# Attention values formed already turned on TensorE's column halves, with GpSimd spreading the row reciprocals and splitting the result

## Chip, core and metric

The kernel runs on one core of one Trainium2 chip. The metric is the device time of one execution in microseconds. The kernel before was timed in three runs: median 666.83 us, from 664.37 to 668.33 us. The profiled execution took 667.52 us, and its span from the first to the last instruction is 665.8 us, so 1.7 us lie outside the span.

## What is computed

Three parts follow one another: windowed attention with a few global keys, a dense two-layer block, and a block with eight experts of which each token takes one.

```python
def _attn_ref(q, k, v, n_global, n_local):      # batch 2, 8 heads, 768 tokens, head size 64, fp32
    scores = scale * np.matmul(q, k.transpose(0, 1, 3, 2))
    ...                                         # keep: 96 local keys or 8 global ones, distance bias
    scores = scores - np.max(scores, axis=-1, keepdims=True)
    a = np.exp(scores)
    a = a / (np.sum(a, axis=-1, keepdims=True) + 1e-09)
    return np.matmul(a, v)
# x = attention output as (1536, 512)
# x = leaky(x @ w_in) @ w_out                    # 512 -> 2048 -> 512
# out = gate * (relu(x @ w1[e]) @ w2[e])         # 8 experts, 512 -> 1024 -> 512
```

The dense block wants the attention result x with its 512 features on the partitions and the tokens along the row, and as two parts: `x_hl` holds a high part (rounded to fp32r) and a low part (what is left of x after the high part is taken off).

## The kernel before

**Pairs and blocks.** The attention works on 8 pairs n (two heads i of one batch, whose 2 x 64 features fill the 128 partitions). A pair has six tiles t of 128 queries. They are taken two at a time, in BLOCKS = 3 blocks per pair, u = 0, 1, 2, with the tiles (2u+1, 2u); blocks are numbered b = 3n + u, from 0 to 23. A query tile needs a window of 256 keys (`k_win`, tile 0 only 128). `par` and `bp` are the halves of the double buffers. The engines run through the pairs with `over_pairs` (L291): the first pair written out, six in a hardware loop, the last written out. VectorE's eight pairs are all written out.

**Order on TensorE** (`pair`, L1061). In block b, TensorE forms the scores of b (L1039, one matmul for each head on its 64 rows), the values of block b-2 (`values`, L1047 to L1059, probabilities stationary, values moving, 64 columns), turns the probabilities of b-1 (`turn_p`, L1042, helper line L1009), and in u = 0 and 1 turns k and q of the next pair (`turn_in`, L1021): fill k_ = 0 in u = 0, fills 1 and 2 in u = 1. In u = 2 it also turns the finished rows of the pair before (`turn_x_in`, L1029). Each fill takes one of two PSUM banks TB and is freed by `turned_out`. There is one PSUM buffer SB for the scores, so the scores of b wait for VectorE's pass over those of b-1 (`m_ready`, L1067). A matmul on fp32 operands appears as two instructions in the profile, a turn as one.

**VectorE** (L756): the biased scores and their minimum (L767) for block b, then `normalise` (L745) for b-2 with its sums, reciprocals and one product into `att2` (L748, L749, L751), then the copies of the fills (L728, L730), and in u = 2 the low part of x (`turned_x`, L738, L742).

**ScalarE** (L427): it copies the turned probabilities of b-1 out of PSUM (`evacuate`, L415), one head before and one head between the exponentials of b (L438), and in u = 2 it writes the high part of x out of the turned bank (L424).

**GpSimd** (L592): once per pair, it makes `k_win`, one instruction for the global keys (L599) and five copies (L602). It waits for `turned_out` at 5n + 2 (L594), which is the fill 1 of that pair, the last that holds parts of k. It does nothing else in this stage.

**SyncE** loads k and q of pair n+2 after `turned_in` tells that those of pair n were turned (L349), and v after `pv_ready`.

After the last pair VectorE signals `attention_done` (L794), on which TensorE, ScalarE and GpSimd wait before the dense block. There GpSimd first makes small tables (L611 to L616), then the low parts of the weights (L622), and TensorE's first matmul (L1122) waits for those.

Of the kernel before, what the change touches and what calls it, by code (L numbers as in the profile page):

```python
# [20 lines left out]
def bass_attention_moe_kernel(nc: bass.Bass, q, k, v, n_global, n_local, w_in, w_out, alpha,  # L21
# [36 lines left out]
    with ExitStack() as ctx:  # L58
# [108 lines left out]
        att2 = sb("att2", [P, 2, QT, P], stack=fa)  # L167
# [48 lines left out]
        x_high = sem("x_high")  # L216
        qk_turned = sem("qk_turned")
# [81 lines left out]
        def x_fill(n, k_):  # L299

            return 5 * n + 6 + k_ - (0 if not isinstance(n, int) or n < NP - 1 else 3 if n == NP - 1 else 6)

# [21 lines left out]
        def _(sp):  # L324
# [78 lines left out]
        def _(act):  # L403
# [7 lines left out]
            with act.If(windowed(act) == 1):  # L411
# [9 lines left out]
                def turned_x(n, k_, f, fpar):  # L421

                    act.wait_ge(turned_in, f + 1)
                    act.copy(x_part(n, False)[:, 512 * k_:min(S, 512 * k_ + 512)], TB[fpar][:, 0:min(512, S - 512 * k_)]  # L424
                             ).then_inc(x_high, 1)

                def pair(n, par, first=False, last=False):  # L427
                    for u in range(BLOCKS):
                        b, bp = BLOCKS * n + u, (par + u) % 2
                        if not first or u:  # L430
                            evacuate(b - 1, (u - 1) % BLOCKS, 1 - bp, 0)
                        for i in range(2):
                            act.wait_ge(m_ready, 2 * b + i + 1)
                            if i and (not first or u):
                                evacuate(b - 1, (u - 1) % BLOCKS, 1 - bp, 1)
                            for a, t in enumerate(TILES(u)):
                                w = WIN if t else P
                                act.activation(p_sc[:, bp, i, a, 0:w], t_sc[:, bp, i, a, 0:w], ACT.Exp,  # L438
                                               bias=neg_m[:, bp, 2 * i + a:2 * i + a + 1], scale=-1.0,
                                               accum_out=sums[:, u, 2 * i + a:2 * i + a + 1]).then_inc(e_ready, 1)  # L440
                        if first and u < 2:
                            biases(2 + 3 * u, 5 + 3 * u)
                        if u == 2 and not first:
                            for k_ in range(2):
                                turned_x(n - 1, k_, x_fill(n, k_), (par + k_) % 2 if not last else x_fill(n, k_) % 2)
# [6 lines left out]
                for k_ in range(2):  # L452
                    turned_x(NP - 1, k_, x_fill(NP, k_), x_fill(NP, k_) % 2)
# [108 lines left out]
        def _(pool):  # L562
# [28 lines left out]
            with pool.If(windowed(pool) == 1):  # L591
                def pair(n, par, first=False, last=False):  # L592

                    pool.wait_ge(turned_out, 4 if first else 5 * n + 2)  # L594
                    if not isinstance(n, int) or n >= 2:
                        pool.wait_ge(s_ready, BLOCKS * n - BLOCKS)
                    glob = k_T[:, par:par + 1, 0:GL].broadcast_to([P, QT - 1, GL])
                    one = ones_gl[:].unsqueeze(1).broadcast_to([P, QT - 1, GL])
                    pool.tensor_tensor(k_win[:, par, :, 0:GL], glob, one, ALU.mult).then_inc(k_win_ready, 1)  # L599
                    for t in range(1, QT):  # L600
# [65 lines left out]
        def _(dve):  # L666
# [14 lines left out]
            for n_, (signal, free) in enumerate(((hT_ready, 2), (hT_used, 2), (x2_copied, 2), (att_ready, 1),  # L681
                                                 (x2_stored, 16), (turned_out, 2), (att_done, 2),
                                                 (e_low, KC), (yrow_free, 1), (y_copied, 1), (logits_ready, 1))):
# [36 lines left out]
            with dve.If(windowed(dve) == 1):  # L720
# [17 lines left out]
                def turned_x(n, k_, xn, fpar):  # L738
                    part = lambda low: x_part(n, low)[:, 512 * k_:min(S, 512 * k_ + 512)]

                    dve.wait_ge(x_high, xn)
                    tt(part(True), TB[fpar][:, 0:min(512, S - 512 * k_)], part(False).bitcast(F32), ALU.subtract  # L742
                       ).then_inc(turned_out, 1)

                def normalise(b, u, bp, par):  # L745
# [3 lines left out]
                    link(dve.reciprocal(rsum[:, u], rsum[:, u]))  # L749
                    dve.wait_ge(pv_ready, b + 1)  # L750
                    tt(att2[:, par, 2 * u:2 * u + 2].rearrange("p a (i d) -> p i a d", i=2),  # L751
                       OB[bp][:, 0:4 * DH].rearrange("p (i a d) -> p i a d", i=2, a=2),
                       rsum[:, u].rearrange("p (i a) -> p i a", i=2).unsqueeze(3).broadcast_to([P, 2, 2, DH]), ALU.mult
                       ).then_inc(att_done, 1)

                def pair(n, par, first=False, last=False):  # L756
                    for u in range(BLOCKS):
# [13 lines left out]
                        if u == 2:  # L771
                            normalise(b - 2, 0, bp, par)
                        elif not first:
                            normalise(b - 2, u + 1, bp, 1 - par)
                        if u < 2 and not last:
                            for k_ in ((0,), (1, 2))[u]:
                                turned_qk(5 * n + 3 + k_, k_, 1 - par, (par + 1 + k_) % 2)
                        if u == 2 and first:
                            dve.memset(credit[:, 12:13], 0.0).then_inc(turned_in, 2)
                            dve.memset(credit[:, 14:15], 0.0).then_inc(turned_out, 2)  # L780
                        if u == 2 and not first:
                            for k_ in range(2):
                                turned_x(n - 1, k_, 2 * n - 1 + k_, (par + k_) % 2 if not last else x_fill(n, k_) % 2)
# [5 lines left out]
                for b in (BLOCKS * NP - 2, BLOCKS * NP - 1):  # L789
                    normalise(b, b % BLOCKS, b % 2, 1)  # L790
                for k_ in range(2):
                    turned_x(NP - 1, k_, 2 * NP - 1 + k_, x_fill(NP, k_) % 2)
                dve.wait_ge(turned_out, x_fill(NP, 1) + 3)
                dve.memset(credit[:, 13:14], 0.0).then_inc(attention_done, 1)  # L794
# [211 lines left out]
        def _(pe):  # L1006
# [13 lines left out]
            with pe.If(windowed(pe) == 1):  # L1020
# [8 lines left out]
                def turn_x_in(n, k_, f, par, fpar):  # L1029
                    pe.wait_ge(att_done, BLOCKS * n + 4 + k_)  # L1030
                    pe.wait_ge(turned_out, f + 1)
                    turn(TB[fpar], [att2[:, par, t ^ 1] for t in range(4 * k_, min(QT, 4 * k_ + 4))], turned_in)

# [13 lines left out]
                def values(b, u, bp, par):  # L1047
                    pe.wait_ge(att_done, b + 1)
                    for i in range(2):
                        pe.wait_ge(eT_ready, 2 * b + i + 1)  # L1050
                        for a, t in enumerate(TILES(u)):
                            dst = OB[bp][:, (2 * i + a) * DH:(2 * i + a + 1) * DH]
                            lhs = [p_T[:, bp, i, a * WIN + c * P:a * WIN + c * P + P] for c in range(2)]
                            if t:
                                pe.matmul(dst, lhs[0], v_win[:, par, t - 1, i], start=True, stop=False)  # L1055
                                last_ = pe.matmul(dst, lhs[1], v_raw[:, par, t, i], start=False, stop=True)  # L1056
                            else:
                                last_ = pe.matmul(dst, lhs[0], v_raw[:, par, 0, i], start=True, stop=True)
                    last_.then_inc(pv_ready, 1)  # L1059

                def pair(n, par, first=False, last=False):  # L1061
                    pe.wait_ge(turned_out, 5 if first else 5 * n + 3)
                    for u in range(BLOCKS):
# [12 lines left out]
                        if u < 2 and not last:  # L1076
                            for k_ in ((0,), (1, 2))[u]:
                                turn_in(5 * n + 3 + k_, k_, n + 1, 1 - par, (par + 1 + k_) % 2)
                        if u == 2 and not first:
                            for k_ in range(2):  # L1080
                                turn_x_in(n - 1, k_, x_fill(n, k_), 1 - par, (par + k_) % 2 if not last else x_fill(n, k_) % 2)
# [10 lines left out]
                turn_x_in(NP - 1, 0, x_fill(NP, 0), 1, x_fill(NP, 0) % 2)  # L1092
                values(END - 1, BLOCKS - 1, (END - 1) % 2, 1)
                turn_x_in(NP - 1, 1, x_fill(NP, 1), 1, x_fill(NP, 1) % 2)
# [194 lines left out]
```

## Time and profile before

| What | Value |
|---|---|
| median of three runs | 666.83 us |
| profiled execution | 667.52 us, span 665.8 us |
| TensorE busy | 618.5 us (93%) |
| VectorE busy | 330.5 us (50%) |
| ScalarE busy | 188.9 us (28%) |
| GpSimd busy | 118.2 us (18%) |
| mean granted TensorE clock | 0.962 |
| attention stage, first scores to `attention_done` | 18.2 us to 130.5 us |

PE is TensorE's matmuls, PEld its weight loads, DVE VectorE, ACT ScalarE, POOL GpSimd, SP SyncE. Shares are of the whole span, and the change touches only the attention stage, about a sixth of it. So the stage's own rows count: how long one pair takes, what each engine does in it, and which wait ends last. PEclk is the clock that TensorE was granted, 1.00 being 2.4 GHz and 0.50 being 1.2 GHz.

### The profile page before, as it was taken

What the parts mean: (1) busy time and instruction counts of PE and PEld (TensorE: products, weight loads), DVE (VectorE), ACT (ScalarE), POOL (GpSimd) and SP (SyncE); (2) the same over time, 40 slices, a digit from 0 to 9 for tenths busy, and PEclk for the clock granted to TensorE, in tenths of its full rate; (3) what the DMA queues carried; (4) which work ended last, traced back from release to release, by engine and by line L of the source; (5) the groups of instructions that cost most, each with busy time, mean ns of one, the idle gap of its engine ahead of it and who ended that gap; (6) DMA issues with size and microseconds to landing.
All of it is one profiled execution on the core that took longest, in us unless ns stands there. A gap on an engine that the chain in (4) does not pass through costs nothing.

```text
span 665.8 us, 10779 instructions
## 1 busy us (share of the span) xinstructions
PE 618.5 (93%) x3344; PEld 524.2 (79%) x3345; DVE 330.5 (50%) x793; ACT 188.9 (28%) x430; POOL 118.2 (18%) x157
## 2 busy tenths in 40 slices
PE   6899999689999999999999989957999999999994
PEld 3588887588898999899988978756777777777773
DVE  5666666378654355444554496453521227722211
ACT  1677677644101000000001220103412226522121
POOL 3111111199500000000000262001111111211110
PEclk8999999989999999999999998957999999999998
DMA  9545654066201000160001000107811015311010
GB/s 126 107 92 115 136 113 108 2 188 184 72 1 48 1 1 0 49 252 0 0 0 47 0 0 0 47 0 254 303 43 47 32 47 185 115 35 47 32 47 13
DMA packets 76522, 48.07 MB, mean 72 GB/s; under 512 B 54735, under 2 KB 62927, under 8 KB 76496
## 3 DMA queue, kind: packets, MB, share of 16 engines
q1 hardware_dynamic: 69728, 40.38, 22.2%
q0 software_dynamic: 2480, 7.34, 3.3%
q10 hardware_dynamic: 4288, 0.04, 0.4%
q8 instruction: 12, 0.20, 0.1%
q14 instruction: 14, 0.11, 0.1%
HBM read 41.46 MB, written 7.08 MB: 73 GB/s over the span
## 4 chain that ended last, share of the span: by engine, by line
PE 77%; DVE 9%; ACT 4%; issue 4%; DMA 3%; DVEq 1%; SPq 1%; POOL 0%; ACTq 0%; POOLq 0%
PE wide L1122 11%; PE wide L1124 10%; PE wide L1123 10%; PE bank L1122 10%; PE bank L1124 10%; PE bank L1123 9%; PE wide L1009 7%; PE wide L1039 3%; ACT p_sc L438 2%; PE bank L1055 2%; PE wide L1171 2%; PE bank L1056 2%; DVE h_l L843 2%; DMA q_raw<-in_q 1%; DVE t_sc L767 1%
## 5 line engine op out<-in xcount | busy, mean ns | idle before, releaser
L840 DVE TENSOR_SCALAR h_act<-bank,alpha_sb 128x384 f32<-128x384 f32 x64 | 39.5, 617 | 116.8 <-PE bank L1124 116.8
L1122 PE MATMUL bank<-x_hl,wts 128*128 (+1 forms) x256 | 89.1, 348 | 3.4 <-POOL wts L622 3.4
L1124 PE MATMUL bank<-x_hl,wts 128*128 (+1 forms) x256 | 87.1, 340 | 0.0
L1123 PE MATMUL bank<-x_hl,wts 128*128 (+1 forms) x256 | 87.1, 340 | 0.0
L1122 PE MATMUL wide<-wts,h_h 128*128 128x512 f32 x192 | 76.4, 398 | 5.9 <-DVE h_l L843 5.9
L1124 PE MATMUL wide<-wts,h_l 128*128 128x512 f32 x192 | 76.4, 398 | 0.0
L1123 PE MATMUL wide<-wts,h_h 128*128 128x512 f32 x192 | 76.1, 397 | 0.0
L635 POOL TENSOR_TENSOR wts<-stage,wts 128x1024 fp32r<-128x1024 f32 x8 | 20.0, 2526 | 208.4 <-ACT wts L506 208.4
L1122 PE MATMUL wide<-wts,hg_h 128*128 x120 | 51.3, 428 | 5.4 <-DVE hg_l L979 5.4
L843 DVE TENSOR_TENSOR h_l<-h_act,h_h 128x384 fp32r<-128x384 f32 x64 | 52.7, 823 | 2.2
L979 DVE TENSOR_TENSOR hg_l<-wide,hg_h 128x512 fp32r<-128x512 f32 x30 | 20.7, 691 | 66.5 <-ACT hg_h L533 50.8
L1122 PEld LDWEIGHTS bank<-x_hl,wts 128*128 128x128 f32 x256 | 49.1, 192 | 5.3 <-issue 3.6
L1122 PE MATMUL bank<-wts,xg_h 128*128 x120 | 50.5, 421 | 1.7 <-DVE xg_l L967 1.7
L1123 PEld LDWEIGHTS bank<-x_hl,wts 128*128 128x128 f32 x256 | 49.0, 191 | 1.7
L1124 PEld LDWEIGHTS bank<-x_hl,wts 128*128 128x128 f32 x256 | 48.9, 191 | 0.0
L1122 PEld LDWEIGHTS wide<-wts,h_h 128*128 128x128 f32 x192 | 36.2, 188 | 15.7 <-DVE h_l L843 6.6
L438 ACT ACTIVATE p_sc<-t_sc,neg_m 128x256 f32<-128x256 f32 x96 | 46.3, 485 | 6.2 <-DVE neg_m L767 6.0
L1124 PE MATMUL bank<-wts,xg_l 128*128 x120 | 47.6, 397 | 0.0
L1123 PE MATMUL bank<-wts,xg_h 128*128 x120 | 47.4, 395 | 0.0
L1124 PE MATMUL wide<-wts,hg_l 128*128 x120 | 47.2, 393 | 0.0
L1123 PE MATMUL wide<-wts,hg_h 128*128 x120 | 46.9, 391 | 0.0
L622 POOL TENSOR_TENSOR wts<-ring,wts 128x512 fp32r<-128x512 f32 x32 | 43.9, 1409 | 0.6 <-ACT wts L476 0.6
(188 smaller groups left out, 1054.0 us busy)
## 6 DMA issues: line engine op xcount, KB each, us to landing
stage<-in_moe_w SPq DMA_DIRECT2D x32, 512.0 KB, 7.0
ring<-in_moe_w_in SPq DMA_DIRECT2D x16, 256.0 KB, 2.8
ring<-in_moe_w_out SPq DMA_DIRECT2D x16, 256.0 KB, 2.8
k_raw<-in_k SPq DMA_DIRECT2D x16, 192.0 KB, 3.5
q_raw<-in_q SPq DMA_DIRECT2D x16, 192.0 KB, 3.9
v_raw<-in_v SPq DMA_DIRECT2D x16, 192.0 KB, 2.9
x_scratch<-x2row SPq DMA_DIRECT2D x4, 768.0 KB, 3.6
v_win<-in_v SPq DMA_DIRECT2D x16, 120.0 KB, 2.8
```

What stands on the lines that cost most here:

```text
L438: act.activation(p_sc[:, bp, i, a, 0:w], t_sc[:, bp, i, a, 0:w], ACT.Exp, bias=neg_m[:, bp, 2 * i + a:2 * i + a + 1], scale=-1.0, accum_ou ...
L622: pool.tensor_tensor(mlp_w(j // 2, m + 1), ring[:, j % RING], mlp_w(j // 2, m).bitcast(F32), ALU.subtract).then_inc(w_low, 1)
L635: pool.tensor_tensor(exp_w(0, kc, 1), stage[:, kc].rearrange("p (m f) -> p m f", m=2), exp_w(0, kc, 0).bitcast(F32), ALU.subtract).then_in ...
L840: link(ts(h, banks[j % 2][:, 0:GW], 0.0, alpha_sb[:, j:j + 1], ALU.min, ALU.mult))
L843: tt(h_l[:, j % 2], h, h_h[:, j % 2].bitcast(F32), ALU.subtract).then_inc(hT_ready, 1)
L979: tt(part(hg_l), wide[0][:, u * 512:(u + 1) * 512], part(hg_h).bitcast(F32), ALU.subtract).then_inc(hg_low, 1)
L1009: last = pe.transpose(dst[:, i * P:(i + 1) * P], src, ident[:])
L1039: last_ = pe.matmul(SB[:, i, a], q_T[half, par, t * P:(t + 1) * P], keys, start=True, stop=True)
L1055: pe.matmul(dst, lhs[0], v_win[:, par, t - 1, i], start=True, stop=False)
L1122: pe.matmul(acc, lhs[0], rhs[0], start=start, stop=False)
L1123: pe.matmul(acc, lhs[0], rhs[1], start=False, stop=False)
L1124: return pe.matmul(acc, lhs[1], rhs[0], start=False, stop=stop)
```

## The change

The values of a block are formed with the value rows stationary (64 columns) and the turned probabilities moving (128 columns), so that the product comes out turned: head 0 on partitions 0 to 63, head 1 on 64 to 127. The row factors have to be turned too: VectorE makes the reciprocals one block earlier (`row_sums`), GpSimd spreads them to 128x256 (`spread`), TensorE turns them with two turns per block into the same bank OB. ScalarE copies the product to `o_T` (`result`), VectorE multiplies it with the factors in PSUM into `xf` (`normalise`), and GpSimd makes the high and the low part of x (`halves`). The turns of x, ScalarE's and VectorE's work on them (`turn_x_in`, `turned_x`) and `att2` are gone, and there are three fills per pair in place of five. GpSimd's `k_win` work for the next pair is taken forward and cut in two, and `attention_done` comes from GpSimd.

```diff
@@ sync
-                    sp.wait_ge(turned_in, 5 * n + 1 if n else 3)
+                    sp.wait_ge(turned_in, 3 * n + 3)
@@ scalar
-                def turned_x(n, k_, f, fpar):
...
+                def result(b, bp):
+                    act.wait_ge(pv_ready, b + 1)
+                    act.copy(o_T[:, bp], OB[bp][:, 0:WIN]).then_inc(o_copied, 1)
                 def pair(n, par, first=False, last=False):
                     for u in range(BLOCKS):
                         b, bp = BLOCKS * n + u, (par + u) % 2
+                        if not first or u == 2:
+                            result(b - 2, bp)
                         if not first or u:
                             evacuate(b - 1, (u - 1) % BLOCKS, 1 - bp, 0)
...
+                result(BLOCKS * NP - 2, (BLOCKS * NP - 2) % 2)
                 for i in range(2):
                     evacuate(BLOCKS * NP - 1, BLOCKS - 1, (BLOCKS * NP - 1) % 2, i)
+                result(BLOCKS * NP - 1, (BLOCKS * NP - 1) % 2)
@@ gpsimd
+                def windows(n, par, t0, t1):
+                    if t0 == 0:
+                        pool.wait_ge(turned_out, 3 * n + 4)
+                        if not isinstance(n, int) or n >= 2:
+                            pool.wait_ge(s_ready, BLOCKS * n - BLOCKS)
...
+                        pool.tensor_tensor(k_win[:, par, :, 0:GL], glob, one, ALU.mult).then_inc(k_win_ready, 1)
+                    for t in range(max(t0, 1), t1):
                         pool.tensor_copy(k_win[:, par, t - 1, GL:WIN], k_T[:, par, t * P - P + GL:t * P + P]
                                          ).then_inc(k_win_ready, 1)
+                def halves(n, u, xp):
+                    part = lambda low_: x_part(n, low_)[:, WIN * u:WIN * u + WIN]
+                    pool.wait_ge(att_done, BLOCKS * n + u + 3)
+                    pool.tensor_copy(part(False), xf[:, xp]).then_inc(x_high, 1)
+                    pool.wait_ge(x_high, BLOCKS * n + u + 1)
+                    pool.tensor_tensor(part(True), xf[:, xp], part(False).bitcast(F32), ALU.subtract).then_inc(x_low, 1)
+                def spread(b, u, bp):
+                    pool.wait_ge(rs_ready, b + 1)
+                    pool.tensor_tensor(r_row[:, bp], rsum[:, u].rearrange("p (i a) -> p a i", i=2).unsqueeze(3
+                                       ).broadcast_to([P, 2, 2, DH]), ones_gl[:, 0:1].unsqueeze(1).unsqueeze(1
+                                       ).broadcast_to([P, 2, 2, DH]), ALU.mult).then_inc(r_spread, 1)
+                def pair(n, par, first=False, last=False):
+                    if first:
+                        windows(0, 0, 0, QT)
+                    for u, (t0, t1) in enumerate(((0, 4), (4, QT), (QT, QT))):
+                        if not first or u:
+                            spread(BLOCKS * n + u - 1, (u - 1) % BLOCKS, (par + u + 1) % 2)
+                        if not last:
+                            windows(n + 1, 1 - par, t0, t1)
+                        if u == 2:
+                            halves(n, 0, par)
+                        elif not first:
+                            halves(n - 1, u + 1, (1 - par + u + 1) % 2)
                 over_pairs(pool, pair)
+                spread(BLOCKS * NP - 1, BLOCKS - 1, (BLOCKS * NP - 1) % 2)
+                for u in range(1, BLOCKS):
+                    halves(NP - 1, u, (NP - 1 + u) % 2)
+                pool.wait_ge(x_low, BLOCKS * NP + 2)
+                pool.memset(pool_mark[:, 0:1], 0.0).then_inc(attention_done, 1)
@@ vector
-                def normalise(b, u, bp, par):
+                def row_sums(b, u):
                     dve.wait_ge(e_ready, 4 * b + 4)
                     link(ts(rsum[:, u], sums[:, u], 1e-9, None, ALU.add))
-                    link(dve.reciprocal(rsum[:, u], rsum[:, u]))
-                    dve.wait_ge(pv_ready, b + 1)
...
+                    dve.reciprocal(rsum[:, u], rsum[:, u]).then_inc(rs_ready, 1)
+                def normalise(b, bp):
+                    dve.wait_ge(o_copied, b + 1)
+                    dve.wait_ge(x_low, b + 1)
+                    tt(xf[:, bp], OB[bp][:, WIN:2 * WIN], o_T[:, bp], ALU.mult).then_inc(att_done, 1)
...
-                        if u == 2:
-                            normalise(b - 2, 0, bp, par)
-                        elif not first:
-                            normalise(b - 2, u + 1, bp, 1 - par)
+                        if b >= 1:
+                            row_sums(b - 1, (u - 1) % BLOCKS)
+                        if b >= 2:
+                            normalise(b - 2, bp)
@@ tensor
                 def values(b, u, bp, par):
                     pe.wait_ge(att_done, b + 1)
+                    pe.wait_ge(r_spread, b + 1)
+                    for a, t in enumerate(TILES(u)):
+                        pe.transpose(OB[bp][:, WIN + t % 2 * P:WIN + t % 2 * P + P],
+                                     r_row[:, bp, a].rearrange("p i d -> p (i d)"), ident[:])
                     for i in range(2):
                         pe.wait_ge(eT_ready, 2 * b + i + 1)
...
+                    for a, t in enumerate(TILES(u)):
+                        for c in range(2 if t else 1):
+                            for i in range(2):
+                                vals = v_win[:, par, t - 1, i] if t and c == 0 else v_raw[:, par, t, i]
+                                last_ = pe.matmul(OB[bp][i * DH:i * DH + DH, t % 2 * P:t % 2 * P + P], vals,
+                                                  p_T[:, bp, i, a * WIN + c * P:a * WIN + c * P + P],
+                                                  start=c == 0, stop=c == 1 or not t)
                     last_.then_inc(pv_ready, 1)
...
-                        if u == 2 and not first:
-                            for k_ in range(2):
-                                turn_x_in(n - 1, k_, x_fill(n, k_), 1 - par, (par + k_) % 2 if not last else x_fill(n, k_) % 2)
```

## Rows read from the trace of the kernel before

**Rows 1.** Busy time by engine in stretches; PEclk follows POOL; the second is one pair.
```profile
core 0: us, PE busy (x) PEld busy (x) DVE busy (x) ACT busy (x) POOL busy (x), PEclk, DMA share, GB/s
69.13:82.48 13.35, 12.99 (x109) 11.29 (x109) 8.97 (x39) 9.54 (x34) 2.10 (x6) 1.00 0.53 113
109.17:117.60 8.43, 7.54 (x63) 6.51 (x62) 4.96 (x24) 5.89 (x22) 0.00 (x0) 1.00 0.28 91
```
**Rows 2.** Timeline of TensorE in one pair: start, us, line, xcount [idle before].
```profile
60.52 1.14 PE L1039 MATMUL wide<-k_win,q_T 64*128 64x256 f32 x8 [0.36 <-DVE neg_m L767]
...
63.42 0.83 PE L1009 MATMUL wide<-ident,p_sc 128*128 128x128 f32 x6
...
64.09 0.38 PE L1009 MATMUL wide<-ident,k_raw 128*128 128x128 f32 x2
...
64.31 0.82 PE L1009 MATMUL wide<-ident,q_raw 128*128 128x128 f32 x6
...
65.05 1.14 PE L1039 MATMUL wide<-k_win,q_T 64*128 64x256 f32 x8
...
66.12 0.43 PE L1055 MATMUL bank<-v_win,p_T 128*128 128x64 f32 x2
...
66.39 0.39 PE L1056 MATMUL bank<-v_raw,p_T 128*128 128x64 f32 x2
...
67.51 1.04 PE L1009 MATMUL wide<-ident,p_sc 128*128 128x128 f32 x8
...
68.39 0.82 PE L1009 MATMUL wide<-ident,att 128*128 128x128 f32 x6
```
**Rows 3.** The same timeline, VectorE and GpSimd after the second fill.
```profile
64.72 0.42 DVE L728 TENSOR_SCALAR k_T<-wide 128x256 f32<-128x256 f32 x1 [0.60 <-PE wide L1009]
...
65.07 1.01 DVE L730 TENSOR_SCALAR q_T<-wide 128x256 f32<-128x256 f32 x2
...
65.66 0.52 POOL L599 TENSOR_TENSOR k_win<-k_T,ones_gl 128x160 f32<-128x160 f32 x1 [11.25 <-DVE q_T L730]
...
66.12 1.64 POOL L602 COPY k_win<-k_T 128x224 f32<-128x224 f32 x5
```
**Rows 4.** Groups by line and shape, 20 to 200 us, of GpSimd: busy, mean ns.
```profile
L622 POOL TENSOR_TENSOR wts<-ring,wts 128x512 fp32r<-128x512 f32 x32 | 43.9, 1409 | 0.6 <-ACT wts L476 0.6
L602 POOL COPY k_win<-k_T 128x224 f32<-128x224 f32 x35 | 11.4, 375 | 0.0
```
**Rows 5.** Timeline, ScalarE in a block, and in u = 2.
```profile
69.63 0.57 ACT L415 COPY p_T<-wide 128x512 f32<-128x512 f32 x1
...
70.09 0.51 ACT L438 ACTIVATE p_sc<-t_sc,neg_m 128x256 f32<-128x256 f32 x1
...
70.60 0.50 ACT L438 ACTIVATE p_sc<-t_sc,neg_m 128x256 f32<-128x256 f32 x1
...
71.09 0.84 ACT L424 CAST x_hl<-wide 128x512 f32 x2
...
71.69 1.02 DVE L742 TENSOR_TENSOR x_hl<-wide,x_hl 128x512 fp32r<-128x512 f32 x2 [3.23 <-ACT x_hl L424]
```
**Rows 6.** Timeline of the end of the stage.
```profile
117.65 1.14 PE L1039 MATMUL wide<-k_win,q_T 64*128 64x256 f32 x8
...
130.46 0.06 DVE L794 MEMSET credit<- 128x1 f32 x1
```
**Rows 7.** Timeline of TensorE, its longest idle spell inside the stage.
```profile
29.52 0.70 PE L1039 MATMUL wide<-k_win,q_T 64*128 64x256 f32 x4 [2.44 <-DVE neg_m L767]
```
**Rows 8.** Timeline of TensorE about 400 us.
```profile
399.58 0.50 PE L1122 MATMUL wide<-wts,h_h 128*128 128x512 f32 x1 [1.80 <-DVE h_l L843]
```
**Rows 9.** Busy time in stretches as rows 1; PEclk is the figure after POOL.
```profile
18.00:29.50 11.50, 8.25 (x63) 6.35 (x62) 6.67 (x32) 8.85 (x28) 2.10 (x6) 1.00 0.68 128
...
397.00:400.40 3.40, 1.60 (x9) 1.14 (x8) 3.37 (x3) 0.03 (x1) 3.40 (x2) 1.00 0.00 0
400.40:403.80 3.40, 3.40 (x10) 2.84 (x9) 3.33 (x3) 0.00 (x0) 3.40 (x2) 0.50 0.00 0
```

More of the change, by code:

```diff
@@ L166, in bass_attention_moe_kernel @@
         rsum = sb("rsum", [P, BLOCKS, 4], stack=fa)
-        att2 = sb("att2", [P, 2, QT, P], stack=fa)
+        xf = sb("xf", [P, 2, WIN], stack=fa)
+        o_T = sb("o_T", [P, 2, WIN], stack=fa)
+        r_row = sb("r_row", [P, 2, 2, 2, DH], stack=fa)
         fa.close()
@@ L216, in bass_attention_moe_kernel @@
         x_high = sem("x_high")
+        x_low = sem("x_low")
+        rs_ready = sem("rs_ready")
+        r_spread = sem("r_spread")
+        o_copied = sem("o_copied")
         qk_turned = sem("qk_turned")
@@ L297, in over_pairs @@
             body(NP - 1, 1, last=True)
-        def x_fill(n, k_):
-            return 5 * n + 6 + k_ - (0 if not isinstance(n, int) or n < NP - 1 else 3 if n == NP - 1 else 6)
         def x_part(n, low):
@@ L591, in _ @@
             with pool.If(windowed(pool) == 1):
[L592 to L600, printed above, removed]
+                def windows(n, par, t0, t1):
[3 more added lines that the diff above has]
+                            pool.wait_ge(s_ready, BLOCKS * n - BLOCKS)
+                        glob = k_T[:, par:par + 1, 0:GL].broadcast_to([P, QT - 1, GL])
+                        one = ones_gl[:].unsqueeze(1).broadcast_to([P, QT - 1, GL])
+                        pool.tensor_tensor(k_win[:, par, :, 0:GL], glob, one, ALU.mult).then_inc(k_win_ready, 1)
+                    for t in range(max(t0, 1), t1):
@@ L682, in _ @@
                                                  (x2_stored, 16), (turned_out, 2), (att_done, 2),
-                                                 (e_low, KC), (yrow_free, 1), (y_copied, 1), (logits_ready, 1))):
+                                                 (x_low, 2), (e_low, KC), (yrow_free, 1), (y_copied, 1), (logits_ready, 1))):
                 dve.memset(credit[:, n_:n_ + 1], 0.0).then_inc(signal, free)
@@ L770, in pair @@
                             last_.then_inc(m_ready, 1)
-                        if u == 2:
-                            normalise(b - 2, 0, bp, par)
-                        elif not first:
-                            normalise(b - 2, u + 1, bp, 1 - par)
+                        if b >= 1:
+                            row_sums(b - 1, (u - 1) % BLOCKS)
+                        if b >= 2:
+                            normalise(b - 2, bp)
                         if u < 2 and not last:
                             for k_ in ((0,), (1, 2))[u]:
[L777 to L783, printed above, removed]
+                                turned_qk(3 * n + 3 + k_, k_, 1 - par, (par + 1 + k_) % 2)
                 for k_ in range(3):
@@ L788, in _ @@
                     pair(n, n % 2, first=n == 0, last=n == NP - 1)
[L789 to L794, printed above, removed]
+                row_sums(BLOCKS * NP - 1, BLOCKS - 1)
+                normalise(BLOCKS * NP - 2, 0)
+                normalise(BLOCKS * NP - 1, 1)
             with dve.Else():
@@ L1027, in turn_in @@
                     turn(TB[fpar], [x.rearrange("p i d -> p (i d)") for x in tiles[4 * k_:4 * k_ + 4]], turned_in)
[L1029 to L1032, printed above, removed]
                 def scores(u, par):
@@ L1048, in values @@
                     pe.wait_ge(att_done, b + 1)
+                    pe.wait_ge(r_spread, b + 1)
+                    for a, t in enumerate(TILES(u)):
+                        pe.transpose(OB[bp][:, WIN + t % 2 * P:WIN + t % 2 * P + P],
+                                     r_row[:, bp, a].rearrange("p i d -> p (i d)"), ident[:])
                     for i in range(2):
                         pe.wait_ge(eT_ready, 2 * b + i + 1)
[L1051 to L1058, printed above, removed]
+                    for a, t in enumerate(TILES(u)):
[5 more added lines that the diff above has]
+                                                  start=c == 0, stop=c == 1 or not t)
                     last_.then_inc(pv_ready, 1)
                 def pair(n, par, first=False, last=False):
-                    pe.wait_ge(turned_out, 5 if first else 5 * n + 3)
+                    pe.wait_ge(turned_out, 3 * n + 5)
                     for u in range(BLOCKS):
@@ L1077, in pair @@
                             for k_ in ((0,), (1, 2))[u]:
-                                turn_in(5 * n + 3 + k_, k_, n + 1, 1 - par, (par + 1 + k_) % 2)
-                        if u == 2 and not first:
-                            for k_ in range(2):
-                                turn_x_in(n - 1, k_, x_fill(n, k_), 1 - par, (par + k_) % 2 if not last else x_fill(n, k_) % 2)
+                                turn_in(3 * n + 3 + k_, k_, n + 1, 1 - par, (par + 1 + k_) % 2)
                 turn_in(0, 0, 0, 0, 0)
```

17 lines of the change are left out of this document (removed).

## Prediction

> **What bounds the kernel now.** I read the view of busy time in stretches first. One pair of heads takes 13.35 us, and TensorE is busy for 12.99 of them, at full clock; VectorE has 8.97, ScalarE 9.54, GpSimd 2.10 [rows 1]. So the attention stage is TensorE's, and in the timeline it has one idle spell per pair, 0.36 us ahead of the scores of u = 1 (about 0.43 with the turn that ends before it), because VectorE is held by x [rows 2, 5]. Work is 12.92 us a pair. GpSimd's six instructions start 1.24 us after the last turn of the second fill, which is the second of the six q turns and starts at 64.42 [rows 2, 3]: the fill is copied from 64.72, and GpSimd begins at 65.66. Before, nobody is near waiting for what follows, since `k_win` is wanted only a block and a half later.
>
> **The change on TensorE, per pair.** A turn costs 0.109 us (eight take from 67.51 to 68.39) [rows 2].
> - Turns of x go, turns of the factors come: six each, 0.66 against 0.66, nothing.
> - Values. Today a block has 16 instructions (u = 1, 2) or 12 (u = 0) at 0.112 us each, from 66.39 to 67.51 ten of them [rows 2]: 1.79 + 1.79 + 1.34 = 4.92. The number of instructions stays. No row shows two column halves at work. The nearest is the scores, on two row halves: eight instructions of 256 columns take 65.05 to 66.12, 1.07 us, where one after the other they would take 8 x 2 x 0.109 = 1.74 at the pace of a 128-column turn [rows 2]. So the two heads overlap there. If column halves overlap as well, two instructions cost 0.112 and the values 2.46, a gain of 2.46; if not, the gain is 0. I take the overlap, because the rows of scores are the nearest case. The Trainium skill, TensorE: Matmul & The Clock Gate, Part 3, gives 2.38 times for three column tiles, so 79% of the full overlap; as an estimate from that page the values would cost 3.1, and the whole sum would be some 5 us higher.
> - Mode changes. Going into half-array work costs time: the last turn ends at 64.96, the scores start at 65.05, and the first score pair takes about 0.1 more than the others; going out, the first values pair takes 0.27 against 0.22 [rows 2]. I estimate 0.14 to 0.19 for a change. The factor turns and the column halves make four changes a block from two, six more a pair: 1.0 us. Bounds: 0 and 1.2.
>
> TensorE's work becomes 12.92 - 2.46 + 1.0 = 11.46 us. By this alone the kernel would gain 1.9 us a pair.
>
> **The new wait.** This decides. GpSimd is in order. In pair n it does, at u = 0: spread(3n-1), the first four `k_win` instructions of pair n+1, halves(3n-2); at u = 1: spread(3n), and so on. The `k_win` part waits for `turned_out` at 3(n+1)+4, and with the two credits that is fill 1 of pair n+1, which TensorE and VectorE make only in block u = 1. So spread(3n) stands behind work that can't begin until late in block 3n+1, and TensorE wants spread(3n) in block 3n+2, right behind the scores, at the head of values(3n). Everything behind it on TensorE waits (the turns of block 3n+1), and ScalarE stands in result(3n), with the exponentials of 3n+2 behind it.
>
> The chain, from the last turn of fill 1: VectorE's copies and the signal to GpSimd 1.24 [rows 2, 3]; the 160-wide product to its successor 0.46 and three copies at 0.32, 1.41 [rows 3]; the high part of x, one copy of 256, 0.41 (224 columns take 0.375) [rows 4]; the low part and the spread, two 256-wide products. The nearest products are 160 wide, 0.52, and 512 wide, 1.41 at the mean [rows 3, 4]; between them 256 is 0.75, and half of the wider one 0.70, which I take, bounds 0.60 and 1.0. Signals between them, TensorE's start and the loop's address registers, 0.05 each for five: about 0.25. Sum 1.24 + 1.41 + 0.41 + 1.40 + 0.25 = 4.7 us. In this time TensorE has one turn, fill 2 (0.44), a mode change 0.09 and the scores 1.07: 1.7 [rows 2]. It stands idle for 3.0 us.
>
> The rest of TensorE's circle, from values(3n) to the last turn of the next fill 1, is 11.46 - 1.7 = 9.75, and 0.5 of waiting for ScalarE: after the spell ScalarE has result(3n), two copies and both exponential pairs to catch up (0.28 + 0.47 + 1.0 + 0.47) [rows 5] before values(3n+1) may start, 0.5 us later than TensorE. Circle: 10.25 + 4.7 = 14.95 us a pair against 13.35: +1.6.
>
> **What is free.** VectorE loses turned_x (1.02 a pair [rows 5]) and otherwise keeps its work. ScalarE loses 0.84 and gains three 256-wide copies, some 0.85 [rows 5]: even. SyncE's loads of k and q are issued on the same event as now. VectorE's new wait for `x_low` asks for halves of two blocks earlier, which GpSimd has done; nothing. GpSimd goes from 2.1 to about 8 us a pair, hidden were it not for its order.
>
> **Sum.** Pair 0: the same wait comes, but the scores of block 3 wait for the biases anyway, 2.44 us [rows 7]; 0. Pair 1 has the first whole spell: its values(3) begin at 41.9 in place of 39.5, 2.4 late (its second fill ends a little earlier thanks to shorter values, then 4.7). Five more circles, pairs 2 to 6: 5 x 1.6 = 8.0. Pair 7 has no next `k_win` and no spell. From values(18), in pair 6, to the end of the stage now 24.2 us (106.2 to 130.46 [rows 6]). After: three blocks with the shorter values, then ScalarE's rhythm of copy and exponentials, then values(23), a ScalarE copy, VectorE's product, GpSimd's copy and product (1.2): laid out in the same way 21.9, so -2.3. That is 2.4 + 8.0 - 2.3 = +8.1, which against the profiled 667.5 (0.7 above the median) gives 675.6.
>
> **The clock.** At 400.4 the granted clock fell to 0.50 for 3.4 us, after a stretch of 3.4 us in which TensorE was busy for 1.60 and stood idle 1.80 at a time [rows 8, 9]. But an idle spell of 2.44 at 27.1 went by at 1.00 [rows 7, 9]. With 3.0 us idle in each of six pairs I expect the fall in most. A fall of 3.4 us costs at most 1.7, less what TensorE would have waited in it: bounds 0 and 1.7, I take 0.8 for each of the six, 4.8 in all. 680.
>
> **Rivals.**
> 1. As forecast, with the clock staying at 1.00: 675.6. Chance 0.23, since one spell of 2.44 passed unpunished.
> 2. Column halves do not overlap. Values keep 4.92 us a pair, all within the circle: 8 x 2.46 = 19.7 more, 695. For it: no row shows column halves, and both heads read the same 128 partitions; against it, the row halves. 0.12.
> 3. Other side: the spread isn't late. The point is the chain: below 3.1 us (13.35 - 10.25) the circle is shorter than today's pair. Then TensorE or ScalarE bounds with 11.5 to 12 us, the stage gains 1.5 in six or seven pairs and 2.3 at the end: 655. For it: GpSimd is idle 11 us a pair now [rows 3], and the values get cheaper. Against: 2.65 of the chain are measured already, with three instructions and their signals to come. This needs my reading of the order to be wrong. 0.10. ScalarE at 9.5 of 12 us would be near the bound then. The Trainium skill, TensorEngine Tiling (Array Packing), Performance Considerations, says the same in general: packing speeds TensorE up and not the copies out of PSUM.
> 4. The lower ends together: products 0.60, mode changes nothing, no wait for ScalarE. Circle 9.0 + 4.45 = 13.4, no change there, with small effects at both ends: 667. 0.05.
>
> **Numbers.** Forecast 680, chance 0.50. A measurement of this kernel tells 0.5%, 3.3 us, from no change. Range 669 to 692: it holds the forecast, rival 1 and their bounds, leaves out rivals 3 and 4 and most of rival 2. Faster 0.10, same 0.05, slower 0.85.
>
> **What would show it.** Right: in each of pairs 1 to 6 TensorE idle for about 3 us ahead of the turns of `r_row` in u = 2, released by GpSimd's spread; GpSimd running `k_win`, x copy, x product, spread without a gap before it; a pair of 15 to 16 us; pair 7 much shorter. Steps: values at 0.11 us for two instructions, start times of the two heads together; 256-wide products at 0.70; granted clock at 0.50 in pieces of the stage. Wrong: no idle ahead of these turns, or products of 256 in much less than 0.6 or more than 1.0, or values at 0.112 for each instruction.

## Result, and the profile after

The changed kernel takes 681.81 us (median of four runs, 676.35 to 683.40) against 667.58 for the kernel before beside it: ratio 1.0205, 95% interval 1.0134 to 1.0276. It is slower by 14 us, where 13 were forecast.

The page of the changed kernel, its head, its busy times and the granted clock in 40 slices of 17 us:

```profile
span 681.2 us, 10882 instructions
...
PE 617.9 (91%) x3344; PEld 512.7 (75%) x3345; DVE 323.3 (47%) x775; ACT 191.1 (28%) x438; POOL 159.2 (23%) x230
...
PEclk8988777789999999999999998965999999999998
```

TensorE is busy for as long as before, GpSimd for 41 us more, and the clock is at 7 and 8 tenths in the slices of the attention. What counts is one pair. Busy time in stretches of the changed kernel; each begins at the turns of `r_row` in u = 2, and the last two figures of interest are POOL busy and PEclk, as in [rows 1]:

```profile
57.51:73.37 15.86, 12.94 (x109) 9.62 (x109) 8.23 (x37) 9.80 (x33) 7.11 (x16) 0.87 0.46 95
...
73.37:90.45 17.08, 14.19 (x109) 10.57 (x109) 8.23 (x37) 9.80 (x33) 7.11 (x16) 0.80 0.42 88
```

A pair takes 15.9 to 17.1 us in place of 13.35 [rows 1], though TensorE's work at full clock fell (it is busy for 11.6 us a pair in the first experiment, whose TensorE program is the same, against 12.99). The timeline of TensorE about one block u = 2 shows where the time goes:

```profile
68.35 0.38 PE L1029 MATMUL wide<-ident,k_raw 128*128 128x128 f32 x2
68.56 0.82 PE L1029 MATMUL wide<-ident,q_raw 128*128 128x128 f32 x6
69.31 1.13 PE L1054 MATMUL wide<-k_win,q_T 64*128 64x256 f32 x8
73.37 0.66 PE L1066 MATMUL bank<-ident,r_row 128*128 128x128 f32 x2 [2.92 <-POOL r_row L617]
73.96 0.70 PE L1074 MATMUL bank<-p_T,v_win 128*64 128x128 f32 x4
74.44 1.07 PE L1074 MATMUL bank<-p_T,v_raw 128*64 128x128 f32 x8
75.44 1.97 PE L1029 MATMUL wide<-ident,p_sc 128*128 128x128 f32 x8
```

After the scores TensorE is idle for 2.92 us, and the profile names GpSimd's spread, line 617, as the one that releases it. Of TensorE's waits between 30 and 131 us, this is all but one:

```profile
PE bank L1066 <- POOL r_row L617: 17.5, 6, 3.0
PE wide L1054 <- DVE neg_m L795: 0.6, 1, 0.6
```

GpSimd in the same stretch of the timeline, which answers to [rows 3]:

```profile
69.90 0.52 POOL L600 TENSOR_TENSOR k_win<-k_T,ones_gl 128x160 f32<-128x160 f32 x1 [5.40 <-DVE q_T L764]
...
70.37 1.00 POOL L603 COPY k_win<-k_T 128x224 f32<-128x224 f32 x3
...
71.32 0.40 POOL L610 CAST x_hl<-xf 128x256 f32 x1
...
71.93 0.72 POOL L612 TENSOR_TENSOR x_hl<-xf,x_hl 128x256 f32 x1 [0.21 <-POOL x_hl L610]
...
72.61 0.61 POOL L617 TENSOR_TENSOR r_row<-rsum,ones_gl 128x256 f32<-128x256 f32 x1
```

GpSimd itself stood idle for 5.40 us, waiting for the second fill, and then did four window instructions and the parts of x before the one product that TensorE wanted. The chain from the last turn of fill 1 (the second q turn, at 68.67) to 73.37 is 1.23 for the copies of the fill, 1.42 for the windows, 0.61, 0.68 and 0.76 for the three others with their signals: 4.70 us.

The clock, again in the stretches of the changed kernel:

```profile
42.00:45.40 3.40, 3.40 (x22) 2.72 (x20) 0.42 (x1) 1.10 (x3) 2.27 (x6) 0.50 0.71 127
...
72.74:79.56 6.82, 6.19 (x31) 4.41 (x32) 0.53 (x2) 3.34 (x11) 3.87 (x8) 0.50 0.53 100
```

It fell to 1.2 GHz once about every idle spell of pairs 1 to 6, twice for 3.4 us and four times for 6.8 us. A turn at 0.50 takes twice as long: the eight `p_sc` turns from 75.44 end after 1.9 us, where those in [rows 2] take 0.88.

**Stage and rest.** The change touches the attention alone, so its price is read best from that stage. From the first scores to GpSimd's first instruction after the attention it took 112.4 us before (18.16 to 130.60) and 130.3 after (18.20 to 148.51): +17.9. From there on the profiled executions differ too, with 2.5 us less for the changed kernel: in every kernel TensorE's clock also falls for 20 to 31 us, beginning somewhere between 420 and 451 us, though the experiments' code there is that of the changed kernel. So the experiments below are told by the stage and by the time. A stage comes from one execution each, and some of these have a fall of the clock in pair 0 or early in pair 1 that others have not; the two executions of the first experiment's kernel differ by 1.7 us. So a difference of 2 us between two stages proves little.

### The profile page after: what moved, and what is told of

It reads as the page before. It is cut to its first block, busy times and chain, and to the rows that moved or that the text cites. A ratio compares the mean times of both kernels' runs of the same rounds, so it can differ in the third digit from the quotient of the medians.

```text
span 681.2 us, 10882 instructions
## 1 busy us (share of the span) xinstructions
PE 617.9 (91%) x3344; PEld 512.7 (75%) x3345; DVE 323.3 (47%) x775; ACT 191.1 (28%) x438; POOL 159.2 (23%) x230
## 4 chain that ended last, share of the span: by engine, by line
PE 78%; DVE 8%; issue 4%; DMA 3%; ACT 3%; POOL 3%; SPq 1%; DVEq 1%; POOLq 0%; ACTq 0%
PE wide L1135 11%; PE wide L1137 10%; PE wide L1136 10%; PE bank L1135 10%; PE bank L1137 9%; PE bank L1136 9%; PE wide L1029 8%; PE bank L1074 4%; PE wide L1054 3%; PE wide L1184 2%; DVE h_l L863 2%; PE bank L1066 1%; DMA q_raw<-in_q 1%; DMA stage<-in_moe_w 1%; ACT p_sc L441 1%
## 5 line engine op out<-in xcount | busy, mean ns | idle before, releaser
L999 DVE TENSOR_TENSOR hg_l<-wide,hg_h 128x512 fp32r<-128x512 f32 x30 | 20.7, 691 | 66.1 <-ACT hg_h L533 49.7
L795 DVE CUSTOM_DVE_ANT_0 t_sc<-wide,bias_t 128x256 f32<-128x256 f32 x96 | 32.9, 399 | 27.8 <-PE wide L1054 24.8
```

What stands on the lines that cost most here:

```text
L795: last_ = dve.tensor_tensor_reduce(t_sc[:, bp, i, a, 0:w], SB[:, i, a, 0:w], bias_t[:, n % HP * 2 + i, 0 if t else 1, 0:w], 1.0, BIG, ALU. ...
L999: tt(part(hg_l), wide[0][:, u * 512:(u + 1) * 512], part(hg_h).bitcast(F32), ALU.subtract).then_inc(hg_low, 1)
```

## Experiments

**1. GpSimd's order alone.**

```diff
-                    for u, (t0, t1) in enumerate(((0, 4), (4, QT), (QT, QT))):
+                    for u, (t0, t1) in enumerate(((0, 0), (0, 4), (4, QT))):
...
-                        if not last:
+                        if not last and u:
                             windows(n + 1, 1 - par, t0, t1)
```

> GpSimd's order alone is changed: in each pair the spread of the factors and the parts of x come before the window instructions of the next pair, which move one block later (u = 1 and 2). Theory (the spread stands behind window work that waits for the second fill): the idle spell of 2.9 us ahead of the turns of r_row is gone in all pairs, the clock stays at 1.00, a pair takes 11.1 to 11.8 us (TensorE's work in blocks u = 0, 1, 2 is 3.9 + 4.1 + 3.0 in the changed kernel at full clock) in place of 16.6, and the time is 650 to 656 us, faster than before and changed. Rival (ScalarE, which now takes the product before the probabilities, or the mode changes of TensorE hold the pair): the spell moves elsewhere and the time stays above 668 us.

Measured: 656.66 us, just above the expected range, ratio to the kernel before 0.9869 (0.9843 to 0.9895); stage 103.8 us. Run once more beside the seventh experiment: 656.49 us, 0.9823 (0.9784 to 0.9862), stage 105.5. The stretches of three pairs, and TensorE's waits between 30 and 110 us:

```profile
57.83:69.70 11.87, 11.60 (x110) 8.66 (x109) 8.22 (x37) 9.72 (x34) 7.17 (x15) 1.00 0.59 127
69.70:81.70 12.00, 11.61 (x110) 8.66 (x108) 8.21 (x37) 9.93 (x34) 7.18 (x15) 1.00 0.63 126
81.70:93.84 12.14, 11.61 (x110) 8.68 (x108) 8.22 (x37) 9.94 (x35) 7.17 (x15) 1.00 0.59 126
```

```profile
PE bank L1074 <- ACT p_T L417: 2.2, 8, 0.4
PE wide L1029 <- DMA q_raw<-in_q: 1.7, 2, 1.4
```

No instruction was added or taken away, and GpSimd does the same 7.2 us of work a pair. The spells are gone, and so are the falls of the clock that followed them; the second execution has one fall of 3.4 us, from 29.9 us on, behind an idle spell of 2.20 us at the scores of block 3, and a stage 1.7 us longer. The stage of the first is 26.5 us shorter than in the changed kernel. So the whole loss, and the loss of a gain of 10 us besides, lay in the place of a few lines in GpSimd's queue. A pair took 12.0 where 11.1 to 11.8 were expected; TensorE waits a little for ScalarE's copies of the probabilities and for q.

**2. The heads one after the other.**

```diff
-                    for a, t in enumerate(TILES(u)):
-                        for c in range(2 if t else 1):
-                            for i in range(2):
+                    for i in range(2):
+                        for a, t in enumerate(TILES(u)):
+                            for c in range(2 if t else 1):
```

> As the changed kernel, with the value products of head 0 all issued before those of head 1, so that following matmuls use the same column half. Theory (column halves overlap when they alternate): four instructions take 0.44 in place of 0.22 us, 2.46 us more a pair, all of it on the circle: 697 to 703 us. Rival (the two heads do not need each other's overlap, narrow weight loads alone made the values short): no change, 682.

Measured: 688.45 us, ratio 1.0364 (1.0333 to 1.0394), stage 135.4 us. Slower than the changed kernel, but by 6.6 us in time and 5.1 in the stage, not by 15 to 21. Two things were wrong in this expectation. TensorE's rows of one block:

```profile
63.73 0.44 PE L1066 MATMUL bank<-ident,r_row 128*128 128x128 f32 x2
64.10 0.43 PE L1074 MATMUL bank<-p_T,v_win 128*64 128x128 f32 x2
64.37 0.38 PE L1074 MATMUL bank<-p_T,v_raw 128*64 128x128 f32 x2
64.59 0.44 PE L1074 MATMUL bank<-p_T,v_win 128*64 128x128 f32 x4
64.81 0.44 PE L1074 MATMUL bank<-p_T,v_raw 128*64 128x128 f32 x4
65.08 0.38 PE L1074 MATMUL bank<-p_T,v_win 128*64 128x128 f32 x2
65.30 0.38 PE L1074 MATMUL bank<-p_T,v_raw 128*64 128x128 f32 x2
65.61 1.09 PE L1029 MATMUL wide<-ident,p_sc 128*128 128x128 f32 x8
```

First, from 64.59 on four instructions start in 0.22 us, not two: TensorE takes up the second head's products, on the free half, while the first head's are still running. So the order costs 0.48 us in such a block (1.51 us from 64.10 to 65.61, against 1.03 in the changed kernel, from 66.61 to 67.64), not 0.89. Second, the clock fell for 3.4 us in each pair and never for 6.8, and the pair is still 17.1 us long (turns of `r_row` at 58.66, 75.75, 92.80). The clock hid what the order cost; it needed the fifth experiment.

**3. The spells filled.**

```diff
                     pe.wait_ge(att_done, b + 1)
+                    for _ in range(fill):     # 5 in u = 2 of pairs 0 to 6, else 0
+                        pe.matmul(OB[bp][:, 0:WIN], warm[:, 0:P], warm[:, 0:WIN], start=True, stop=True)
                     pe.wait_ge(r_spread, b + 1)
```

> As the changed kernel, with five more fp32 matmuls of 256 columns (2.1 us of work) in the idle spell ahead of the turns of r_row in u = 2 of pairs 0 to 6; they write a region that the value products overwrite. Theory (idle spells make the granted clock fall, and the falls cost some 1.0 us a pair on top of the wait): no stretch at 0.50 between 18 us and the end of the stage, the turns of r_row begin no later after the second fill, and the time falls by 5 to 7 us to 675 to 677. Rival (the falls come from the mix of work, not from the spell, or are hidden behind waits): 682 or, where the filler delays the turns, more.

Measured: 667.39 us, ratio 1.0023 (0.9998 to 1.0048), stage 120.7 us. The stretches between the turns of `r_row` in u = 2, and two of these turns:

```profile
42.14:56.67 14.53, 13.81 (x119) 10.50 (x119) 8.32 (x37) 9.81 (x33) 7.14 (x16) 1.00 0.52 105
56.67:71.23 14.56, 13.82 (x118) 10.51 (x118) 8.31 (x37) 9.81 (x33) 7.13 (x16) 1.00 0.52 106
```

```profile
56.67 0.44 PE L1068 MATMUL bank<-ident,r_row 128*128 128x128 f32 x2 [0.45 <-POOL r_row L617]
...
71.23 0.44 PE L1068 MATMUL bank<-ident,r_row 128*128 128x128 f32 x2 [0.48 <-POOL r_row L617]
```

The next block's products, which wait for ScalarE:

```profile
60.64 0.44 PE L1076 MATMUL bank<-p_T,v_win 128*64 128x128 f32 x4 [0.26 <-ACT p_T L417]
```

The turns still wait for the spread, but only 0.45 us are left idle, the clock stays at 1.00 in all these pairs, and a pair takes 14.55 us. So added useless work made the kernel 14 us faster than the changed one. That is twice what was expected.

The stage is 9.6 us shorter (130.3 - 120.7), but that is not what the falls cost. This execution has a fall of its own in pair 0, from 20.7 to 24.1 us, which the changed kernel's has not, and its first scores begin 2.5 us earlier, only for TensorE to wait 2.49 us for q behind them. Cut at the turns ahead of values(3), in u = 2 of pair 1 (in the kernel before, at the values themselves), the stages compare so:

| Piece of the stage | before | changed | filled |
|---|---|---|---|
| first scores to values(3) | 21.3 us (to 39.43) | 23.5 us (to 41.70) | 26.4 us (to 42.14) |
| values(3) to the end | 91.2 us | 106.8 us | 94.3 us |

```profile
39.43 0.43 PE L1055 MATMUL bank<-v_win,p_T 128*128 128x64 f32 x2
...
41.70 0.41 PE L1066 MATMUL bank<-ident,r_row 128*128 128x128 f32 x2 [2.95 <-POOL r_row L617]
...
42.14 0.44 PE L1068 MATMUL bank<-ident,r_row 128*128 128x128 f32 x2 [0.52 <-POOL r_row L617]
```

These are TensorE's rows at the cut, one of each kernel in the order of the table. All falls of the changed kernel's pairs lie in the second piece: they cost 106.8 - 94.3 = 12.5 us, about 1.3 for each of the two short ones (15.86 - 14.55) and 2.5 for each of the four long ones (17.08 - 14.55). What is left of the loss of 17.9 us is the wait itself, 5.3 us: 2.2 in the first piece, where the clock is at 1.00 in both kernels, and 3.1 in the second.

**4. Only the parts of x moved ahead.**

```diff
+                        if u == 0 and not first:
+                            halves(n - 1, 1, (1 - par + 1) % 2)
                         if not last:
                             windows(n + 1, 1 - par, t0, t1)
                         if u == 2:
                             halves(n, 0, par)
-                        elif not first:
-                            halves(n - 1, u + 1, (1 - par + u + 1) % 2)
+                        elif u == 1 and not first:
+                            halves(n - 1, 2, (1 - par) % 2)
```

> As the changed kernel, with only the parts of x of u = 0 (copy and product, 1.29 us from 71.32 to 72.61) moved ahead of the window instructions. Theory: the chain from the second fill to the turns of r_row gets 1.3 us shorter, the spell 1.6 in place of 2.9 us, and the time falls by 6 to 7 x 1.3 = 8 to 9 us to 673; if spells of 1.6 us let the clock stay up, by 6 more, to 667. Rival (the spell is set by something other than this chain): no change.

Measured: 663.71 us, ratio 0.9959 (0.9929 to 0.9988), stage 115.2 us. Three of the turns:

```profile
53.48 0.41 PE L1068 MATMUL bank<-ident,r_row 128*128 128x128 f32 x2 [1.64 <-POOL r_row L617]
...
66.82 0.41 PE L1068 MATMUL bank<-ident,r_row 128*128 128x128 f32 x2 [1.65 <-POOL r_row L617]
...
81.47 0.41 PE L1068 MATMUL bank<-ident,r_row 128*128 128x128 f32 x2 [1.64 <-POOL r_row L617]
```

The spell shrank by 1.28 us, what was taken out of the chain (1.29). A pair at full clock takes 13.34 us (53.48 to 66.82), 1.2 less than the 14.55 of the third experiment. The clock fell twice for 3.4 us in these six pairs, as against six falls: the pair from 66.82 to 81.47 has one and takes 14.65. Pair 0 has a third fall, from 20.4 us on. The dose works as the theory says, and the clock gives more on top: the time is 18 us below the changed kernel's, where 8 to 15 were expected.

**5. The heads one after the other, with the order of the first experiment.** The edits of 1 and 2 together.

> GpSimd's order as in the first experiment and the heads' products one after the other as in the second, so that the overlap is priced with the clock at 1.00 and TensorE as the bound. In the second experiment the products of a block with four steps took 1.51 us (64.10 to 65.61) against 1.03 in the changed kernel (66.61 to 67.64): TensorE takes the second head's matmuls up while the first head's still run, so only half of the overlap was lost. Theory (TensorE bounds the pair, products cost what their issue takes): 0.48 us more in 16 blocks and about 0.3 in 8, some 10 us in the stage, 103.8 to 114, and 666 to 668 us. Rival (ScalarE bounds the pair): under 3 us more.

Measured: 662.56 us, ratio 0.9925 (0.9895 to 0.9955), stage 112.6 us; 666 to 668 were expected. A pair at full clock takes 12.9 us (57.27 to 70.17) against 12.0. The stage is 8.8 us longer than the 103.8 of the first experiment, but this execution has a fall of 3.4 us from 28.6 us on. The first kernel's second execution has one at nearly the same place, from 29.9 us on, and a stage of 105.5, so the order costs 7.1 us, like with like. So the overlap of the column halves is real, about half of it is worth 7 to 9 us, and TensorE bounds the pair once the wait is gone: with ScalarE as the bound, under 3 were expected.

**6. Factor turns ahead of the scores.**

```diff
+                        ahead = u == 2 or (u == 1 and not first)
+                        if ahead:
+                            factors(b - 2, (u + 1) % BLOCKS, bp)    # waits for att_done and r_spread, two turns
                         scores(u, par)
```

> GpSimd's order as in the first experiment, and TensorE turns the factors ahead of the scores in u = 1 and 2, behind other full-array turns, so that a block has three changes of the array's mode in place of four. Theory (TensorE bounds the pair and a change costs 0.1 to 0.15 us): 0.2 to 0.3 us less a pair, 2 us less in the stage than the first experiment's 103.8 us, 654 to 655 us. Rival (the earlier wait for the spread, or ScalarE, takes it back): no change or slower than 656.7.

Measured: 653.82 us, ratio 0.9784 (0.9747 to 0.9822), stage 102.4 us. Time and stage lie where they were expected, but that this kernel is faster than the first one isn't shown: the interval overlaps that of the first kernel's second measurement (0.9784 to 0.9862), and the rows bear the reason out by half only. In u = 1 the piece from the first k turn to the next turns of probabilities went from 3.04 us (68.05 to 71.09) to 2.89 (68.74 to 71.63). In u = 2 it stayed at 3.20 (71.81 to 75.01 and 72.34 to 75.54): one change of mode less, but the factor turns start 0.1 us late behind their own wait. That is 0.15 us a pair, and waits for q take it back: TensorE has five of them here, 1.8 us in all. The four pairs between the factor turns of values(6) and values(18) take 48.25 us (49.39 to 97.64) against 47.96 in the first kernel (50.02 to 97.98). What the stage has gained, 1.4 us, lies ahead of them, where the first kernel waited 1.40 us for q at one place.

**7. Loads of k and q ahead of v.**

```diff
-                for n in range(NP - 2):
-                    sp.wait_ge(turned_in, 3 * n + 3)
-                    load_qk(n + 2)
-                    sp.wait_ge(pv_ready, BLOCKS * n + BLOCKS)
-                    load_v(n + 2)
+                for n in range(NP - 1):
+                    if n < NP - 2:
+                        sp.wait_ge(turned_in, 3 * n + 3)
+                        load_qk(n + 2)
+                    if n:
+                        sp.wait_ge(pv_ready, BLOCKS * n)
+                        load_v(n + 1)
```

> As the sixth experiment, with SyncE issuing the loads of k and q of pair n+2 three blocks earlier, ahead of the load of v that stands before them in its queue. In the sixth experiment TensorE waited for q in five of the pairs, 1.8 us in all, 0.6 at most; in the kernel before and in the changed one it did so once. Theory (with pairs of 12 us these loads are the next thing that is late): the waits for q go, the stage takes 100.5 to 101 us in place of 102.4, 651 to 652 us. Rival (another wait takes their place, ScalarE above all): the stage stays at 102 us.

Measured: 650.64 us, ratio 0.9759 (0.9729 to 0.9789), stage 100.8 us, against 656.49 (0.9823) for the first experiment's kernel beside it. Its four pairs between the same turns take 45.95 us (47.72 to 93.67), 11.49 each, and this execution has a fall in pair 0, from 20.6 us on, that the sixth's has not. Between 35 and 100 us the list of waits has no line for q left. Those that lead it now:

```profile
POOL r_row L619 <- DVE rsum L778: 16.3, 17, 2.3
DVE t_sc L797 <- PE wide L1056: 9.3, 17, 0.6
ACT o_T L428 <- PE bank L1080: 7.1, 18, 0.6
PEld bank L1080 <- ACT p_T L419: 4.4, 11, 0.5
```

The first three are idle time of engines that wait for work; the fourth is TensorE's, for ScalarE's copies. So the sixth and seventh edits together took 6 us off the first kernel; which part is whose was not run side by side. This is the fastest version found: 2.4% below the kernel before and 31 us below the changed one.

> The first experiment's kernel once more, beside the seventh on the same chip, as the measure for the sixth and seventh: 655 to 658 us.

That was the measure for the last two, told with the first.

## Why the prediction was right

**The wait.** Right in place, kind and size. The chain was put at 4.7 us and is 4.70; the spell at 3.0 and is 2.9; the windows 1.41 against 1.42, 256-wide products 0.70 against 0.72 and 0.61, the start of the windows 1.24 against 1.23. The place, u = 2 of pairs 0 to 6, is right: 1.92 us at 26.68 in pair 0, which was hidden as said (TensorE comes to values(1) 12.43 us after the first scores in both kernels), and 2.9 in each of pairs 1 to 6. The first experiment shows that it is the order of GpSimd's queue: with the same instructions in another order the spells are gone.

**TensorE's work.** The overlap of the column halves was taken from the row halves, and four instructions start in 0.22 us (experiments 2 and 5 show that the pairing does it). The estimate from the 2.38 times for three column tiles that the Trainium skill gives (TensorE: Matmul & The Clock Gate, Part 3) would have been too dear: two halves give the full 2 here. Changes of the array's mode: 0.14 to 0.19 forecast, about 0.15 read, two factor turns and the change behind them taking 0.37 us where two turns take 0.22. TensorE's work a pair was put at 11.46; a pair of the seventh experiment, with one change of mode less, takes 11.49 us, of which TensorE waits 0.22 for ScalarE. The circle was put at 14.95 with the clock at 1.00 and is 14.55 (experiment 3). The term that was too large is the 0.5 us of waiting for ScalarE behind the spell: with the clock up it is 0.26 in each pair (experiment 3), and in the changed kernel's slow stretches there is none.

**The clock.** Right in direction, wrong in size. The sum had 0.8 us for each of six pairs, 4.8 in all, with 1.7 as the bound of one; the falls cost 12.5 (experiment 3), more than six falls at the bound, 10.2. The step that failed is that every fall lasts 3.4 us: four of the six lasted 6.8, and such a pair lost 2.5 us. The two of 3.4 cost 1.3 each, within the bound and above the 0.8.

**The sum.** The stage without the clock was put at +8.1 and is +5.3 (experiment 3): 2.2 for 2.4 up to values(3), 6.0 for 8.0 in the five circles (1.2 each, not 1.6), and -2.9 for -2.3 at the end. The clock was put at +4.8 and is +12.5. So it is +17.9 for +12.9, with two errors against each other. The time came out within 2 us of the forecast because these errors partly cancel, because the rest of the profiled execution was shorter by 2.5, and because the time of the changed kernel itself spreads over 7 us. So the closeness of 681.8 to 680 is in good part luck. Most of the loss was the clock, where the forecast had it the other way round.

**Rivals.** Clock at 1.00 (675.6): excluded, and its number is too high as well, since with the clock up from pair 1 on the kernel takes 667.4; the stage is then 8.3 us longer than before and the time only 0.8. In the profiled executions the difference lies outside the stage (first scores 2.5 us earlier, the part from the first dense matmul to the end 525.5 against 532.9 us, where the clock's long fall was shorter). Outside the stage all nine profiled executions of the changed kernel and the experiments are shorter than the one of the kernel before, by 1.3 to 10 us of 553; whether the change has a share in that stays open. No overlap (695): excluded by experiments 2 and 5. The other side (655): this is what the kernel does once the spread isn't late, 656.7 and 656.5; its price was right, its condition did not hold here. The lower ends together (667): excluded, the chain was in the middle of its bounds, and mode changes do cost. Its price was also added up slightly too high: from its own terms, the circle is 11.46 - 1.0 - 1.7 = 8.8 and the chain 4.5, so 13.3 us and not 13.4.

## What to carry to other kernels

When work moves to an engine that was nearly idle, its queue order matters more than its load: list for each instruction what it waits for and who waits for it, and look for a wanted result behind a wait for something that the same customer makes later. GpSimd had 7 of 16 us to do and still held TensorE for 3. Where an edit adds idle spells to the bound engine, count the granted clock too: here it added 12.5 us to a loss of 5.3, and it hid the price of another edit, so price edits with the clock up. And before one stage is taken from another, look for falls that only one of the two executions has.

## What the runs showed of the hardware

- Five matmuls of no use in each spell shortened the stage from pair 1's spell on by 12.5 us (106.8 to 94.3), the wait they stood in staying where it was.
- Two kernels with different work in a pair, the changed one and the second experiment, both settled at 17.05 to 17.10 us a pair, one with falls of 6.8 us and the other of 3.4.
- Matmuls on the two column halves overlap even if they are not next to each other in the program: the second head's were taken up while the first's last four instructions still ran.
- A fall can follow an idle spell of 1.65 us (experiment 4, in two pairs of six); the other four spells of the same length were followed by none, and neither was one of 2.44 us in the kernel before [rows 7].
